# Attention stage of a fused attention and mixture kernel: transposes grouped by step, scores in 64-row tiles, a deeper pipeline

## What was changed

All transposes of a slot become one group, `turn(s)`: q and k of step s, both tails of 64 rows in one tile, and the probabilities of step s-3, all as full 128x128 tiles. Two ScalarE copies take the group out of PSUM. The scores are made per head with 64 rows of contraction, each head in a bank of its own. The pipeline is deeper: in slot s TensorE runs attend(s-5), turn(s) and score(s-1). The loops of the stage are unrolled, the first k is loaded from ScalarE's queue, v lies in the space of `dn_lo`, and the splits of the early weights and five groups of layer 1 are spread over the last slots. GpSimd's order of work stays: pair q of step i, load v of step i-2.

```diff
-    EARLY_CHUNKS = (0, 1, 2, 4)
-    LAG = 2
-    LOOPS = 2
-    TAIL = LAG + 1 + 4 * LOOPS
-    TAIL_CHUNKS = [(), (), range(0, 1), range(1, 2), range(2, 5), range(5, KF), ()]
-    assert STEPS + LAG - TAIL == len(TAIL_CHUNKS)
-    FIRST = 3
-    PT_PARTS = (slice(0, FIRST * 128), slice(FIRST * 128, S))
-    AHEAD = 2
-    assert FIRST * 128 <= 512
+    LASTB = STEPS - B
+    EARLY = {13: (0,), 14: (1,), 15: (2, 3)}
+    SPLIT = {14: (0,), 15: (1,), 16: (2, 3), 17: (4, 5), 18: (6, 7)}
+    AHEAD = 5
...
-        q_in = [carve((RUN + 1) * 128).rearrange("p (c h) -> p c h", h=128) for _ in range(2)]
-        k_in = [carve(NPAIR * 128).rearrange("p (c h) -> p c h", h=128) for _ in range(2)]
-        v_in = [carve(NCH * 128).rearrange("p (c h) -> p c h", c=NCH) for _ in range(2)]
-        qT = [carve(S) for _ in range(2)]
-        kT = carve(NCH * 128)
+        q_in = [carve(FULL).rearrange("p (c h) -> p c h", h=128) for _ in range(2)]
+        k_in = [carve(FULL).rearrange("p (c h) -> p c h", h=128) for _ in range(2)]
+        tail_in = [carve(128) for _ in range(2)]
+        turned_sb = [carve(3 * S).rearrange("p (x s) -> p x s", x=3) for _ in range(2)]
         prob = [carve(NPAIR * 128) for _ in range(2)]
-        probT = carve(S)
         rmax = carve(2 * NPAIR)
         rsum = carve(2 * NPAIR)
         ident = carve(128)
         wg_raw = carve(KD * E).rearrange("p (k e) -> p k e", k=KD)
-        T_ps, S_ps, O_ps = (ps[:, b * 512:b * 512 + n] for b, n in ((0, S), (2, NPAIR * 128), (6, S)))
-        PT_BANK = 4
+        v_at = nc.alloc_sbuf_tensor_at("v_at", [128, 2, NCH, 128], fp32, offset=dn_lo_at)
+        v_in = [v_at[:, x, :, :] for x in range(2)]
+        T_ps = ps[:, 0:3 * 512].rearrange("p (x s) -> p x s", x=3)
+        TAIL_ps = ps[:, 3 * 512:3 * 512 + 256]
+        S_BANK = 4
+        S_ps = ps[:, S_BANK * 512:(S_BANK + 2) * 512].rearrange("p (h x) -> p h x", h=2)[:, :, 0:NPAIR * CH]
+        O_ps = ps[:, 6 * 512:6 * 512 + S]
...
+            def load_k(i):
+                j, b, par = i // B, i % B, i % 2
+                wait(sp, turned, i - 1)
+                for x, src in enumerate((q, k)):
+                    sp.dma_start(tail_in[par][x * CH:(x + 1) * CH, :].rearrange("p (h d) -> p h d", h=2),
+                                 src[b, 2 * j:2 * j + 2, FULL:S, :].rearrange("h p d -> p h d")
                                  ).then_inc(k_loaded[par], 16)
...
             def pair_heads(i):
                 pool.wait_ge(q_loaded[i % 2], 32 * (i // 2 + 1))
-                wait(pool, turned, 2 * (i - 2) + 1)
-                pool.tensor_copy(q_in[i % 2][:, 0:RUN, :].rearrange("p c (h d) -> p h c d", h=2),
+                wait(pool, turned, i - 1)
+                pool.tensor_copy(q_in[i % 2].rearrange("p c (h d) -> p h c d", h=2),
                                  q_runs[i % 2].rearrange("p h (c d) -> p h c d", c=RUN)).then_inc(q_paired, 1)
...
             def load_v(i):
                 j, b, par = i // B, i % B, i % 2
                 wait(pool, attended, i - 1)
                 for h in range(2):
                     pool.dma_start(v_in[par][h * CH:(h + 1) * CH, :, h * HD:(h + 1) * HD],
...
+            for i in range(STEPS + 2):
+                if i == 2:
                     for part in range(2):
                         pool.wait_ge(ident_made, 3 + part)
                         pool.affine_select(out=stack_id[:, :], in_=stack_id[:, :], compare_op=ALU.not_equal,
                                            fill=1.0, base=-part * E, pattern=[[-1, E]],
                                            channel_multiplier=1).then_inc(ident_made, 1)
+                    pool.wait_ge(zeroed, 2)
                 if i < STEPS:
                     pair_heads(i)
-                if i >= LAG:
-                    load_v(i - LAG)
+                if i >= 2:
+                    load_v(i - 2)
...
+            def copy_turned(s):
+
+                part = slice(0 if s < STEPS else 2, 3 if s >= 3 else 2)
+                act.wait_ge(turned, s + 1)
+                nc.scalar.activation(turned_sb[s % 2][:, part, 0:FULL], T_ps[:, part, :], ACT.Copy).then_inc(copied, 1)
+                nc.scalar.activation(turned_sb[s % 2][:, part, FULL:S],
+                                     TAIL_ps[:, 0:3 * CH].rearrange("p (x s) -> p x s", x=3)[:, part, :],
+                                     ACT.Copy).then_inc(copied, 1)
+
...
+            for s in range(STEPS):
+                if s >= 5:
+                    store_x_hi(s - 5)
+                if s >= 2:
+                    exp_scores(s - 2)
+                copy_turned(s)
+                for j in SPLIT.get(s, ()):
+                    weight_hi(0, j)
...
+            def shift(i):
                 dve.wait_ge(scored, i + 1)
+                most = rmax.rearrange("p (h c) -> p h c", h=2)
+                nc.vector.tensor_reduce(most, scores_of(S_ps), AX_X, ALU.max).then_inc(row_max, 1)
                 dve.wait_ge(row_max, i + 1)
+                wait(dve, turned, i + 2 if i >= 2 else 0)
+                nc.vector.tensor_tensor(prob_as_scores(i), scores_of(S_ps),
+                                        most.unsqueeze(3).to_broadcast([128, 2, NPAIR, CH]),
                                         ALU.subtract).then_inc(shifted, 1)
...
+            for s in range(2, STEPS):
+                shift(s - 2)
+                if s >= 5:
+                    store_x_lo(s - 5)
+                normalise(s - 2)
+                for j in SPLIT.get(s, ()):
+                    weight_lo(0, j)
...
+            def turn(s):
+                last = None
+                wait(pe, copied, 2 * s)
+                if s < STEPS:
+                    pe.wait_ge(q_paired, s + 1)
+                    pe.wait_ge(k_loaded[s % 2], 64 * (s // 2 + 1))
+                    for c in range(RUN):
+                        nc.tensor.transpose(T_ps[:, 0, :].rearrange("p (t c) -> p c t", c=RUN)[:, c, :],
+                                            q_in[s % 2][:, c, :], ident)
+                    for c in range(RUN):
+                        nc.tensor.transpose(T_ps[:, 1, c * 128:(c + 1) * 128], k_in[s % 2][:, c, :], ident)
+                    last = nc.tensor.transpose(TAIL_ps[:, 0:128], tail_in[s % 2], ident)
+                if s >= 3:
+                    i = s - 3
+                    pe.wait_ge(prob_ready, i + 1)
+                    for c in range(NPAIR):
+                        dst = T_ps[:, 2, c * 128:(c + 1) * 128] if c < RUN else TAIL_ps[:, 128:256]
+                        last = nc.tensor.transpose(dst, prob[i % 2][:, c * 128:(c + 1) * 128], ident)
                 last.then_inc(turned, 1)
...
+            def score(i):
+                pe.wait_ge(copied, 2 * (i + 1))
                 wait(pe, shifted, i)
+                last = None
                 for n in range(2 * NPAIR):
+                    c, half = min(n, NCH - 1), slice(64 * (n % 2), 64 * (n % 2) + 64)
+                    for h in range(2):
+                        rows = slice(h * HD, (h + 1) * HD)
+                        last = nc.tensor.matmul(S_ps[half, h, (n // 2) * CH:(n // 2 + 1) * CH],
+                                                turned_sb[i % 2][rows, 0, c * CH:(c + 1) * CH],
+                                                turned_sb[i % 2][rows, 1, c * CH:(c + 1) * CH], start=True, stop=True)
                 last.then_inc(scored, 1)
...
+            def attend(i):
+                pe.wait_ge(copied, 2 * (i + 4))
+                pe.wait_ge(v_loaded[i % 2], 32 * (i // 2 + 1))
                 wait(pe, x_split, i)
+                last = None
                 for c in range(NCH):
                     for h in range(2):
                         rows = slice(HD * h, HD * (h + 1))
+                        last = nc.tensor.matmul(O_ps[rows, c * CH:(c + 1) * CH], v_in[i % 2][:, c, rows],
+                                                turned_sb[(i + 3) % 2][:, 2, c * CH:(c + 1) * CH], start=True, stop=True)
                 last.then_inc(attended, 1)
...
+            turn(0)
+            score(0)
+            turn(1)
+            for s in range(2, STEPS):
+                if s >= 5:
+                    attend(s - 5)
+                turn(s)
+                score(s - 1)
+            attend(STEPS - 5)
+            turn(STEPS)
+            score(STEPS - 1)
+            attend(STEPS - 4)
+            turn(STEPS + 1)
+            up(0, 0, fresh=True, groups=[0])
+            attend(STEPS - 3)
+            up(0, 0, fresh=True, groups=[1])
+            turn(STEPS + 2)
+            up(0, 0, fresh=True, groups=[2])
+            attend(STEPS - 2)
+            up(0, 0, fresh=True, groups=[3])
+            attend(STEPS - 1)
+            up(0, 0, fresh=True, groups=range(4, AHEAD))
...
+                        if s == 0:
+                            for j in range(AHEAD):
+                                weight_hi(0, KF + j)
```

(237 more changed lines are left out.)

## The computation

```python
# q, k, v: (B=4, H=8, S=576, D=64), attention only inside chunks of 64 tokens
scores = matmul(q_c, k_c.T) / sqrt(D)            # per (b, h, chunk): 64 x 64
attn = exp(scores - max(scores)); attn /= sum(attn) + 1e-9
x = matmul(attn, v_c)                            # -> (2304 tokens, 512)
h = x @ w_in; x = (h - tanh(h)) @ w_out          # layer 1, d_ff 2048
P = exp(x @ w_gate - max); 8 rounds of row and column normalisation
out = sum_e P[:, e] * (relu(x @ w1[e]) @ w2[e])  # layer 2, 8 experts, d_ff 1024
```

## Where the time went without the edit

| | |
|---|---|
| median of 3 runs | 2020.53 us |
| profiled execution, its own time | 2023.52 us |
| its span | 2021.8 us |
| TensorE busy | 1994.6 us (99%) |
| VectorE busy | 1106.0 us (55%) |
| ScalarE busy | 781.4 us (39%) |
| GpSimd busy | 545.9 us (27%) |
| chain that ended last | PE 93%, DVE 2%, ACT 2%, DMA 1% |

### One profiled run, no edit

The page is one execution under the profiler, slowest core; times in us unless marked ns, Lnnn a source line. Parts: engine busy times, 40 slices in busy tenths (PEclk is TensorE's granted clock), DMA queues, the critical chain, the costliest instruction groups (busy, mean ns, idle before and its releaser), DMA issues.

```text
span 2021.8 us, 30820 instructions
## 1 busy us (share of the span) xinstructions
PE 1994.6 (99%) x11031; PEld 1828.4 (90%) x11031; DVE 1106.0 (55%) x1767; ACT 781.4 (39%) x1481; POOL 545.9 (27%) x732
## 2 busy tenths in 40 slices
PE   7999999999999999999999999999999999999999
PEld 5799999999888999888999889998899998899988
DVE  5853334446875665545655556555456554555553
ACT  5732223234523444333443334443334433344432
POOL 3300000000433233333233333333323333333330
PEclk9999999999999999999999999999999999999999
DMA  5620001033212222112532122221252221122211
GB/s 146 167 74 1 1 22 53 2 108 120 84 48 68 73 73 73 62 58 66 192 94 73 52 68 77 73 72 54 63 200 84 74 68 57 62 73 73 73 62 42
DMA packets 97009, 150.89 MB, mean 75 GB/s; under 512 B 32688, under 2 KB 52656, under 8 KB 96944
## 3 DMA queue, kind: packets, MB, share of 16 engines
q1 hardware_dynamic: 78000, 94.94, 15.3%
q0 software_dynamic: 18944, 55.07, 8.6%
HBM read 134.23 MB, written 15.73 MB: 74 GB/s over the span
## 4 chain that ended last, share of the span: by engine, by line
PE 93%; DVE 2%; ACT 2%; DMA 1%; issue 1%; POOL 1%; SPq 0%; POOLq 0%; DVEq 0%; ACTq 0%
PE ps L1603 12%; PE ps L1601 12%; PE ps L1599 12%; PE ps L1538 11%; PE ps L1540 11%; PE ps L1539 11%; PE ps L1417 7%; PE ps L1419 7%; PE ps L1418 7%; DMA up_raw<-in_moe_w 1%; PE ps L1360 1%; ACT acc L568 1%; PE ps L1339 1%; PE ps L1350 1%; PE ps L1372 1%
## 5 line engine op out<-in xcount | busy, mean ns | idle before, releaser
L1603 PE MATMUL ps<-dn_hi,h_lo 128*128 128x512 f32 x1152 | 449.5, 390 | 0.0
L1601 PE MATMUL ps<-dn_lo,h_hi 128*128 128x512 f32 x1152 | 449.4, 390 | 0.0
L1599 PE MATMUL ps<-dn_hi,h_hi 128*128 128x512 f32 x1152 | 448.6, 389 | 0.0
L510 POOL DMA_DIRECT2D up_raw<-in_moe_w x288 | 209.0, 730 | 683.2 <-DVE up_lo L1042 235.3
L1538 PE MATMUL ps<-X_hi,up_hi 128*128 128x384 f32 x768 | 258.5, 337 | 2.7 <-ACT sum_a L742 1.4
L1540 PE MATMUL ps<-X_hi,up_lo 128*128 128x384 f32 x768 | 257.8, 336 | 0.0
L1539 PE MATMUL ps<-X_lo,up_hi 128*128 128x384 f32 x768 | 257.4, 335 | 0.0
L1603 PEld LDWEIGHTS ps<-dn_hi,h_lo 128*128 128x128 f32 x1152 | 216.2, 188 | 45.2
L1601 PEld LDWEIGHTS ps<-dn_lo,h_hi 128*128 128x128 f32 x1152 | 216.2, 188 | 43.2
L1599 PEld LDWEIGHTS ps<-dn_hi,h_hi 128*128 128x128 f32 x1152 | 216.3, 188 | 42.9
L1116 DVE SCALAR_TENSOR_TENSOR acc<-ps,P,acc 128x512 f32<-128x512 f32 x126 | 94.6, 751 | 278.6 <-PE ps L1603 278.6
(11 more groups left out here) (152 smaller groups left out, 3534.6 us busy)
## 6 DMA issues: line engine op xcount, KB each, us to landing
dn_raw<-in_moe_w SPq DMA_DIRECT2D x192, 256.0 KB, 2.6
up_raw<-in_moe_w POOLq DMA_DIRECT2D x96, 256.0 KB, 3.2
up_raw<-in_moe_w POOLq DMA_DIRECT2D x192, 128.0 KB, 2.9
xs<-X_hi SPq DMA_DIRECT2D x28, 192.0 KB, 2.4
xs<-X_lo SPq DMA_DIRECT2D x28, 192.0 KB, 2.6
acc<-in_v POOLq DMA_DIRECT2D x32, 144.0 KB, 3.4
X_hi<-xs SPq DMA_DIRECT2D x6, 768.0 KB, 4.2
X_lo<-xs SPq DMA_DIRECT2D x6, 768.0 KB, 5.7
```

Source lines behind the costliest of these rows:

```text
L510: pool.dma_start(up_raw[:, at * 256:at * 256 + width].rearrange("p (k f) -> p k f", f=128), w1_v[ds(e, 1), :, kt, f * 128:(f + 1) * 128].r ...
L1599: nc.tensor.matmul(dst, hh[:, f, cols], dn_hi[:, f, :], start=f == 0, stop=False, skip_group_check=True)
L1601: nc.tensor.matmul(dst, hh[:, f, cols], dn_lo[:, f, :], start=False, stop=False, skip_group_check=True)
L1603: last = nc.tensor.matmul(dst, hl[:, f, cols], dn_hi[:, f, :], start=False, stop=f == KF - 1, skip_group_check=True)
```

## Measured

The kernel now needs 0.87% more time.

| | before | after |
|---|---|---|
| median of 6 runs | 2020.35 us (2017.87 to 2022.90) | 2038.16 us (2035.20 to 2040.71) |
| ratio after to before | | 1.0087 (95% interval 1.0074 to 1.0100) |
| span of the profiled execution | 2021.8 us | 2035.2 us |

The change makes the kernel 0.87% slower, 17.8 us by the medians and 13.4 us by the two profiled spans. The profiled execution of the kernel before took 2023.52 us, more than any of the six in the table, so the spans show less of the loss than the medians do.

The account below looks back on a forecast made before the run. TensorE limits the step before; after the change a loop through GpSimd sets about 6.4 us. Loop +14, won back about 12, burst about 2 give +4 us at the fast pace; slow pace adds +15. Predicted 2037 us, range 2018 to 2056.

Parts of the forecast that it names:

- The loop: Attention step: GpSimd's load of v waits for attend, the pairing of q behind it delays the next turn; step about 6.4 us.
- The cost of the loop at the fast pace: Attention steps with TensorE at its fast pace: 11 steps lengthened by 1.3 us each, +14 us.
- The slow pace: Attention steps: 2.4 us idle per step slows TensorE, slow step near 9 us; about half of +30 us taken, +15 us.
- The time won back: Around the attention steps: an earlier start, two groups fewer before the first scores, and a denser end give back about 12 us.
- The burst of down weights: Behind the end of attention: a burst of down weights costs about 2 us.
- The other side: Attention step: GpSimd loop hidden or shorter than read, VectorE sets 4.7 us, kernel 2011 us; chance of faster 0.14.

## Looking back

### Why the prediction was right

**The main cause.** The kernel became slower because the deeper pipeline tied GpSimd's load of v to the attend that TensorE runs directly ahead of the next turn, with the pairing of q for that turn queued behind the load. Each of the turns of steps 5 to 15 then waited 2.5 us. Taking the load out of the way of the pairing, with nothing else changed, brought the kernel from 1.0087 to 0.9948 of the time of the kernel before (2013.4 us), and the ten periods between the turns of steps 5 and 15 from 68.6 to 46.0 us. Tying the two together in the old kernel, by a swap of two GpSimd operations, made that one slower by 44 us. So the cause is shown in both directions.

**The loop, 6.4 us a step.** It was forecast as 3.66 us from attend to the end of the pairing, 1.6 us of transposes and 1.0 us of scores. These three add up to 6.3 us and not to 6.4. Measured were 3.65, 1.65 and 0.74 us, with 0.11 us between the pairing and the turn: a step of 6.15 us at the fast pace. The idle time before the turn was forecast as 2.4 us and measured as 2.49. The scores were cheaper than forecast. The Trainium skill, page "TensorEngine Tiling (Array Packing)", section "Theoretical Speedup", puts a small dimension of up to 64 at "Up to 2×". The trace agrees in kind: scores at full contraction held TensorE for 1.24 us in the kernel before, those in 64x64 tiles for 0.74 us, a factor of 1.7, with weight loads and 40 records in place of 20 included.

**The cost of the loop at the fast pace, +14 us.** It was forecast as 11 steps at 1.3 us each. Eleven turns did wait. The ten periods between the turns of steps 5 and 15 would take 61.4 us at the fast pace against 51.2 us before, +10.2 us; the eleventh, from the turn of step 4 to that of step 5, took 6.5 us (21.65 to 28.19 us) against 5.1 us before (30.92 to 36.00 us), +1.5 us. Together that is 11.7 us: the number of steps was right, and each cost 1.1 us.

**The slow pace, +15 us.** The mechanism held and its size did not. The forecast took about half of what it would cost to have every step slow at 9 us. Half of the ten periods were slow, alternating, but a slow one was 7.5 to 7.65 us, since only the turn ran at the slow level and the scores and attend behind it were fast again (0.81 and 1.27 us in both kinds of step). With 14 transposes of the identity put into each idle gap of the changed kernel the alternation vanished and the ten periods took 61.3 us in place of 68.6 us, so the pace cost 7.2 us, half of what was forecast. The Trainium skill, page "TensorE: Matmul & The Clock Gate", section "HAM oscillation — how this bites in real kernels", describes a loop with waits of about 3 to 5 us in which every iteration starts at the slow level. The waits here were 2.49 us, shorter than those, and the turn of every second step was slow, though the same 2.49 us stood ahead of the fast ones.

**The time won back, 12 us.** The turn of step 4, the last ahead of the loop, started 9.3 us earlier (21.65 against 30.92 us), and from the turn of step 15 to the first down product of layer 1 the change was 2.4 us shorter: 11.7 us together. The size was right. The reason given for the early start, fewer groups ahead of the first scores, covers 2.7 us of the 9.3 (first scores at 8.71 against 11.40 us). The other 6.6 us came between the first scores and the turn of step 4, where the changed kernel's turns were fast from 17.09 us on (0.63 us for four transposes), while the old scores still took 2.40 us at 24.50 us. No run separates this earlier rise of the pace from the shorter steps.

**The burst of down weights, +2 us.** This term was mis-sized. From the first down product of layer 1 to the end the change took 6.2 us more than before. Of this, 5.1 us lie in the first 37 down products (11.32 against 6.24 us). TensorE stood idle there for 2.6 us (0.21, 0.72, 1.42 and 0.24 us), and nine products in a row then took 0.45 to 0.69 us in place of 0.33 us, at a granted clock of 0.83 from 130 to 140 us; the modelled ends of the products hide a part of the waits, so the two are not split further. With the first four of these weights split between the last attends, the 37 products took 6.24 us again. The other 1.1 us of the 6.2 lie behind them and are no more than the scatter of the traces there (1892.1 to 1895.8 us).

**The sum.** Forecast were 14 + 15 + 2 - 12 = 19 us, which is 2039.5 us; the time put on record, 2037 us, lies 2.5 us below this sum without a reason. The traces give 11.7 + 7.2 + 6.2 - 11.7 = 13.4 us. The medians give 17.8 us, and the 4.4 us between the two lie in no stretch that the traces show: they are the distance of the two profiled executions from their medians. The errors of the pace (too large by 8 us) and of the loop (too large by 2 us) were partly cancelled by the burst (too small by 4 us). That the total lay within 2 us of the medians is in part luck; the direction, the loop and its length are not.

**The other side.** The forecast held that without the loop VectorE would set a step of about 4.7 us and the kernel would take 2011 us. With the load of v moved out of the way of the pairing the step was 4.54 us with VectorE busy for 30.08 of 32 us, and the kernel took 2013.4 us. With the burst of down weights taken out too it took 2010.2 us.

### What to carry to other kernels

When a pipeline is made deeper, follow every buffer's release through the queue of the engine that refills it, and ask what stands behind that refill: an operation behind it in the same queue waits too, though it needs nothing of it. A queue that looks idle, as GpSimd's did with 4.16 of 10 us busy, can close the loop that sets the step. And memory borrowed from a later stage moves that stage's preparation behind the borrower's last use: look at the first instructions of the next stage as well.

### What the runs showed of the hardware

- With an idle gap of 2.5 us in each step TensorE ran at its slower level of 1.2 GHz for part of every second step: four transposes took 1.08 us in place of 0.63 us. With transposes of the identity in the gap, which left 0.77 us idle, every turn was fast: transposes in the gap, with no other work there, kept the fast level. In the kernel before, products behind 2.72 us of idle time at 104 to 107 us rose from 0.33 to 0.52 us.
- The granted clock reads 1.00 in the first 10 us of the changed kernel, though its first turn took 1.08 us for four transposes, as in the slow steps, and 1.00 in the first 28 us of the kernel before, whose scores took 2.40 us there in place of 1.31 us. At the start of these traces the length of a known instruction tells the pace better than that column.
- The scores in 64x64 tiles, each head in its own PSUM bank, held TensorE for 0.74 us a step in place of 1.24 us. Fourteen full transposes in one group took 1.65 us; before, three groups of five with one partial tile each took 0.79 us apiece, 2.37 us.
